# Unread matmuls before the first attention matmul and during the pipeline's fill

**Trace summary.** The page is one execution under the profiler, slowest core; times in us unless marked ns, Lnnn a source line. Parts: engine busy times, 40 slices in busy tenths (PEclk is TensorE's granted clock), DMA queues, the critical chain, the costliest instruction groups (busy, mean ns, idle before and its releaser), DMA issues.

```text
span 1347.2 us, 17363 instructions
## 1 busy us (share of the span) xinstructions
PE 1296.5 (96%) x6577; PEld 1147.9 (85%) x6577; DVE 490.2 (36%) x1089; ACT 363.0 (27%) x680; POOL 150.7 (11%) x220
## 2 busy tenths in 40 slices
PE   6999996699999997999999999999999999999999
PEld 4888885588888885899999999999999999999998
DVE  4332225655555454335313313313313313323321
ACT  3333333244444442312212212212212212212211
POOL 7332413111111015200000000000000000000000
PEclk9999999699999997999999999999999999999999
DMA  6362203144444455300300201201101101100000
GB/s 138 84 200 63 62 1 134 37 173 173 170 169 168 168 192 178 126 1 9 117 1 24 101 0 45 80 0 62 63 0 62 62 0 62 62 0 0 21 26 23
DMA packets 23397, 102.97 MB, mean 76 GB/s; under 512 B 4416, under 2 KB 9024, under 8 KB 19264
## 3 DMA queue, kind: packets, MB, share of 16 engines
q1 hardware_dynamic: 16928, 85.97, 19.0%
q0 software_dynamic: 3360, 11.01, 2.8%
q10 hardware_dynamic: 3072, 5.51, 1.2%
HBM read 87.75 MB, written 10.30 MB: 73 GB/s over the span
## 4 chain that ended last, share of the span: by engine, by line
PE 93%; DVE 3%; DMA 2%; issue 1%; ACT 1%; POOL 0%; SPq 0%; POOLq 0%; DVEq 0%
PE bank L691 13%; PE bank L690 13%; PE bank L689 13%; PE bank L671 13%; PE bank L672 12%; PE bank L673 12%; PE bank L613 7%; PE bank L597 2%; PE bank L566 2%; PE bank L598 2%; PE bank L578 1%; PE bank L723 1%; DMA x_sb<-x_dram,gather_at 1%; PE bank L635 0%; DMA q_raw<-in_qT 0%
## 5 line engine op out<-in xcount | busy, mean ns | idle before, releaser
L671 PE MATMUL bank<-xTh,w1h 128*128 128x384 f32 (+1 forms) x1024 | 343.4, 335 | 3.0 <-DVE xTl L1081 1.6
L672 PE MATMUL bank<-xTl,w1h 128*128 128x384 f32 (+1 forms) x1024 | 341.0, 333 | 0.0
L673 PE MATMUL bank<-xTh,w1l 128*128 128x384 f32 (+1 forms) x1024 | 341.0, 333 | 0.0
L691 PE MATMUL bank<-w2h,hl 128*128 128x512 f32 (+1 forms) x768 | 302.1, 393 | 0.0
L690 PE MATMUL bank<-w2l,hh 128*128 128x512 f32 (+1 forms) x768 | 300.8, 392 | 0.0
L899 ACT ACTIVATE hh<-bank 128x384 fp32r<-128x384 f32 (+1 forms) x256 | 123.4, 482 | 655.0 <-PE bank L673 655.0
L689 PE MATMUL bank<-w2h,hh 128*128 128x512 f32 (+1 forms) x768 | 299.8, 390 | 0.0
L1101 DVE SCALAR_TENSOR_TENSOR hl<-bank,hh 128x384 fp32r<-128x384 f32 (+1 forms) x256 | 139.4, 545 | 367.5 <-ACT hh L899 367.5
L671 PEld LDWEIGHTS bank<-xTh,w1h 128*128 128x128 f32 x1024 | 194.2, 190 | 5.5 <-issue 2.1
L672 PEld LDWEIGHTS bank<-xTl,w1h 128*128 128x128 f32 x1024 | 194.2, 190 | 1.2
L673 PEld LDWEIGHTS bank<-xTh,w1l 128*128 128x128 f32 x1024 | 194.0, 189 | 0.0
(11 more groups left out here) (166 smaller groups left out, 769.2 us busy)
## 6 DMA issues: line engine op xcount, KB each, us to landing
raw<-in_w SPq DMA_DIRECT2D x16, 2048.0 KB, 8.4
raw<-in_w1b SPq DMA_DIRECT2D x8, 2048.0 KB, 7.8
raw<-in_w2b SPq DMA_DIRECT2D x8, 2048.0 KB, 7.7
k_raw<-in_kT SPq DMA_DIRECT2D x16, 288.0 KB, 4.7
y_dram<-x_sb ACTq DMA_DIRECT2D x16, 256.0 KB, 3.9
q_raw<-in_qT SPq DMA_DIRECT2D x8, 288.0 KB, 5.2
q_two<-w2l SPq DMA_DIRECT2D x8, 288.0 KB, 3.3
x_dram<-x_sb SPq DMA_DIRECT2D x1, 2304.0 KB, 9.3
```

What stands on the lines that cost most here:

```text
L671: pe.matmul(dst, w1h[:, c, fs], xTh[:, c, ts], start=(c == 0), stop=False)
L672: pe.matmul(dst, w1h[:, c, fs], xTl[:, c, ts], start=False, stop=False)
L673: mm = pe.matmul(dst, w1l[:, c, fs], xTh[:, c, ts], start=False, stop=(c == DC - 1))
L691: mm = pe.matmul(dst, hl[:, f, ts], w2h[:, f, :], start=False, stop=(f == FC - 1))
```

**Old kernel.**

| what | value |
| --- | --- |
| time, median of 3 runs | 1350.82 us (1350.05 to 1351.1) |
| the profiled execution, its time | 1348.92 us |
| its span in the trace | 1347.2 us |
| mean granted clock of TensorE | 0.984 |
| TensorE matmuls, busy | 1296.5 us (96%), 6577 instructions |
| weight loads, busy | 1147.9 us (85%) |
| VectorE, ScalarE, GpSimd busy | 490.2 us, 363.0 us, 150.7 us |
| TensorE in the chain that ended last | 93% |
| L613 (mix): instructions, mean of one | 480, 379 ns |

**Reference program.**

```python
def _attn_ref(q, k, v, s):
    scores = scale * np.matmul(q, k.transpose(0, 1, 3, 2))
    bias = -(cum[:, :, :, None] - cum[:, :, None, :])     # cum: running sum of max(s, 0)
    scores = np.where(causal, -1000000000.0, scores + np.minimum(bias, 0.0))
    scores = scores - np.max(scores, axis=-1, keepdims=True)
    attn = np.exp(scores)
    attn = attn / (np.sum(attn, axis=-1, keepdims=True) + 1e-09)
    return np.matmul(attn, v)

def reference(...):
    x = attn_out.transpose(0, 2, 1, 3).reshape(B * S, H * D)
    x = _moe_ref(x=x, **moe_kwargs)       # top 2 of 8 experts
    return _moe2_ref(x=x, **moe2_kwargs)  # all 8 experts, balanced shares
```

**Patch.** It adds a function that multiplies a tile of ones (128 by 128, f32) by the first columns of the tile `causal` (f32, zeros in columns 0 to 511) into the last PSUM bank, which nobody reads and which the mix of unit 1 is the first to write afterwards. It is called seven times with 512 columns after the wait for the constants and ahead of the first rough score, and once with 256 columns in each of the eleven steps k < 0, behind the rough score and ahead of the turns and scores of that step.

```diff
+        WARM_UPS = 7
         LOW_CHUNKS = 4
...
+            def keep_warm(cols):
+                pe.matmul(bank[:, BANKS - 1, 0:cols], ones[:], causal[:, 0:cols], start=True, stop=True)
+
             pe.wait_ge(const_ready, 6)
+            for _ in range(WARM_UPS):
+                keep_warm(BANK)
             for k in range(-ROUGH_AHEAD, ALL):
                 if k + ROUGH_AHEAD < ALL:
                     rough(k + ROUGH_AHEAD)
+                if k < 0:
+                    keep_warm(BANK // 2)
                 for n, part in turns_at(k):
                     turn_max(n, part)
```

**Effect.** Run time went down by 1.6%.

The changed kernel takes 1329.54 us (median of 4 runs, 1328.57 to 1330.32) against 1350.61 us before: a ratio of 0.9844, with a 95% interval from 0.9827 to 0.9861. It is 21.1 us faster, where 2.2 us slower had been forecast. Its profiled execution took 1328.57 us (span 1326.8 us), and its mean granted clock is lower than before, 0.932 against 0.984.

A forecast was written before the change was run, and what follows sets the result against it. TensorE was taken to bound the kernel from its first matmul on. The seven add nothing, nine of the eleven 1.3 us and the last two 0.9 us: 2.2 us later, 1353.0 us, between 1351.2 and 1355.0.

The forecast's parts named there:

- There is no slow clock to lift.: From the first matmuls on: granted clock is 1.00 and remains so; the first three (1,088 columns in 1.30 us) match later pace.
- TensorE bounds attention without a gap: From about 19 us through attention: TensorE is busy without a gap, so whatever is put into its queue moves the end.
- The seven cost nothing: Ahead of the first rough score: 7 x 0.86 = 6.0 us from 2.37 us, done 3.7 us before the wait ends.
- The eleven cost 2.2 us, 0.43 us each: In the fill: nine take 3.9 us, 2.6 us hidden in waits, 1.3 us stick out; the last two add 0.9 us.
- The size of a call: Each added f32 matmul: two instructions at the fp32r pace, 0.86 us for 512 columns, 0.43 us for 256.
- The strongest way to a faster kernel: In the fill: full clock shown wrongly, 4 us of matmuls shrink to 2, about 1349 us; faster by over 0.2%: 0.04.

**Why the prediction missed.**

**The main cause.** Before, TensorE did the whole of attention at 1.2 GHz, half its full clock. The eleven matmuls in the pipeline's fill raised it to 2.4 GHz at about 16 us. Attention then took 6.74 us a unit (one head of one batch, 16 in all) instead of 12.28, until a stall of 10.4 us at 62 us lost the clock again: a lead of 20.75 us by then, of the 21.1 us gained. With only the eleven the kernel took 1329.5 us; with only the seven, 1350.7 us, as before.

**What the prediction said, point by point.** It forecast 1353.0 us, 2.2 us slower, as the price of added work with nothing to pay for it.

- "There is no slow clock to lift." This is the step that failed. The prediction took the granted clock of 1.00 in the first 200 us at its word and checked it only against "the pace of later ones" that were themselves in attention, and just as slow. The comparison that would have settled it was in the profile before. One 512-column fp32r matmul of attention followed in 0.43 us; in the second expert layer of the same kernel, by the chain of waits at 1000 us, it was 0.23 us:

```profile
1000.07 0.23 PE bank L691
1000.75 0.23 PE bank L691
```

  512 columns in 0.43 us are 1.2 columns per ns, and in 0.23 us 2.2. Both stretches are shown with a clock of 1.00, so one of the two was wrong. With the seven alone the records begin early, and show 0.50 throughout attention at 12.28 us a unit.

- TensorE bounds attention without a gap, so what is put into its queue there moves the end. This was right, and it is why a doubled clock came through almost whole: 12.28 to 6.74 us a unit is a factor of 1.82.

- The seven cost nothing, as they are done before the wait for k and q ends. This was right, though they took 7.8 us and not the 6.0 reckoned: they end at 10.2 us, the first rough score starts at 12.16 us instead of 12.10, and without the eleven they change nothing (ratio 0.9995).

- The eleven cost 2.2 us, 0.43 us each. The size of a call was wrong too. It was put at two instructions at the pace of fp32r matmuls (512 columns in 0.43 us), and an f32 instruction costs about twice that: at the full clock 48 of 512 columns took 20.82 us, 0.43 us each, against 0.23 us for an fp32r one; at the half clock, with the seven alone, the first six instructions took 5.49 us, 0.9 us each, against 0.43 us. The profile before hinted at it, as three f32 turns of 128 columns took 0.64 us, 0.21 us each, where the fp32r pace gives 0.11 us. The 0.43 us put on a call of 256 columns is therefore what it costs at the full clock, and half of what it costs at the pace that the prediction reckoned with. But the clock rose among the eleven, the later steps of the fill went faster, and unit 2 started only 0.7 us later (22.23 against 21.50 us). So the delay was small for another reason than the one given.

- The strongest way to a faster kernel that was named was the profile showing the full clock where the work ran at half pace. It was the true one. But it was priced for the fill alone, at about 2 us, and not for the 190 us of attention behind it, and the chance of faster was put at 0.04.

**Why the gain is 21 us and not more.** At the full clock head 4's copy of k is needed about 6 us after it is issued (56.3 us, idle from 62.2 us), where before there were 12 us (81.4 to 93.4 us). Behind the two 2 MB weight loads it took 16.3 us to land, 3.1 us for most heads. TensorE idled 10.4 us, the clock fell to 0.50 at about 63.5 us, and it stayed there for the other 117 us of attention. With the two loads moved behind the last head's, the changed kernel took 1268.9 us, 60.6 us less, and the longest copy of a head's k then took 3.5 us to land. The same move without the added matmuls changed nothing (ratio 0.9998, 0.9987 to 1.0008). With 24 unread matmuls in the stall and the loads unmoved it took 1289.5 us, though the 24 cost 20.6 us themselves. So the stall cost little as a wait and much as a loss of the clock.

**The rule behind it.** Of the clock the Trainium skill says, on the page "TensorE: Matmul & The Clock Gate", section "What's actually happening", that "the default state is throttled, and activity releases the throttle". The runs agree in part: attention ran at the slow level, 12.28 us a unit, until added matmuls lifted it, and at 6.74 us behind them. But not every activity lifts it: attention's own matmuls, with TensorE busy 20 of 20 us, did not in 190 us. The same page's section "HAM oscillation — how this bites in real kernels" tells of waits for DMA that bring the slow clock back; the 10.4 us stall is one, and here the stream behind it did not recover in the other 117 us of attention. Its section "Seeing it yourself" warns that the clock's events in a trace are not to be trusted one by one. What misled here was not an event but the 1.00 that the profile shows ahead of the first one (221 us before), at half pace.

**What stays open.** Six matmuls in the middle of attention raised the clock too (1306.3 us), so the fill is not special. Which property of them does it, their columns, their type or their being unbroken, was not tried, nor how few would do. Nor is it shown what decides whether the clock that the seven bring survives the wait behind them: it was lost at about 12.3 us in the full change, after an idle time of 1.97 us, and held through the fill in the execution with the bridged stall, whose instructions are the same up to there, after one of 0.98 us (1.00 from 12 to 16 us, 19 matmuls). That put unit 2 only 0.65 us earlier (21.58 against 22.23 us).

**What to carry to other kernels.**

Check the clock by pace: take one form of matmul and compare how far apart it follows itself in two stages, above all ahead of the first change of clock in the records, where 1.00 may mean only that nothing was recorded. If a long stage that TensorE bounds runs at the half pace, a few microseconds of dense, unread matmuls at its start can be worth tens: six of them in the middle of attention gave 45 us here. Then look for what the faster stage needs sooner: a single wait of 10 us cost 60 us here, so bulk loads belong behind the small copies that the next step waits for.

**What the runs showed of the hardware.**

- The clock has a memory. The same stream of attention, without a gap in TensorE's busy time, stayed at 0.50 for 140 us (60 to 200 us, with the seven alone) and at 1.00 for over 100 us (16 to 120 us, with the loads moved), by what came just before it.
- Matmuls of ones by zeros raise the clock (six of them in attention, 12.28 us a unit ahead and 6.74 behind) and hold it (1.00 from 64 to 70 us, with 24 of them in the stall).
- A busy share of 100% says nothing of the clock: TensorE was "busy" for 20.00 of 20 us with 88 instructions and with 159.
- An f32 matmul of 512 columns ran as two instructions of 0.43 us at the full clock (48 in 20.82 us), against one of 0.23 us for fp32r.
